# Feed-forward tokens in 5 chunks of 464 (the last 448) in place of 6 of 384, with three low buffers of g

**Profile.** How to read it: one execution, slowest core, us unless ns; L and a number is a source line. 1 busy time by engine, 2 the same in 40 slices (tenths; PEclk the granted TensorE clock), 3 DMA queues, 4 the chain that set the end, 5 groups by cost and what they waited for, 6 DMA issues and landing times.

```text
span 1032.9 us, 17295 instructions
## 1 busy us (share of the span) xinstructions
PE 1026.4 (99%) x6642; PEld 1025.5 (99%) x6642; DVE 379.9 (37%) x599; ACT 360.4 (35%) x645; POOL 270.6 (26%) x247
## 2 busy tenths in 40 slices
PE   8999999999999999999999999999999999999998
PEld 8999999999999999999999999999999999999998
DVE  5777777754232332322423455121121121211211
ACT  2454445434232322322323445233232332322322
POOL 1444333222222222222222222212222222222221
PEclk9999999999999999999999999999999999999999
DMA  3333333212000000000000232000000000000000
GB/s 89 93 104 106 106 109 109 69 53 82 1 1 1 1 0 0 0 0 0 0 0 0 81 122 82 1 1 32 1 30 0 0 30 0 30 0 0 30 0 30
DMA packets 31303, 36.05 MB, mean 35 GB/s; under 512 B 19889, under 2 KB 23089, under 8 KB 31281
## 3 DMA queue, kind: packets, MB, share of 16 engines
q1 hardware_dynamic: 31120, 35.69, 10.9%
q10 hardware_dynamic: 160, 0.07, 0.0%
HBM read 31.03 MB, written 4.72 MB: 35 GB/s over the span
## 4 chain that ended last, share of the span: by engine, by line
PE 99%; DVE 0%; DMA 0%; ACTq 0%; issue 0%
PE h_ps L690 39%; PE out_ps L708 39%; PE kv_ps L614 7%; PE num_ps L639 6%; PE proj_ps L589 6%; PE qT_ps L626 2%; PE qT_ps L649 1%; DMA w_twice<-w_phi 0%; DVE u L454 0%; DVE row_max L446 0%; DVE xT L505 0%; DVE w_bd_lo L549 0%; ACTq L299 0%; DVE w_bd_hi L545 0%
## 5 line engine op out<-in xcount | busy, mean ns | idle before, releaser
L288 POOL TENSOR_TENSOR g_lo<-g_buf,g_hi 128x384 fp32r<-128x384 f32 x192 | 194.4, 1013 | 617.3 <-ACT g_hi L385 617.3
L708 PE MATMUL out_ps<-g_lo,w_hi_a 128*128 128x384 f32 x576 | 193.6, 336 | 0.0
L708 PE MATMUL out_ps<-g_hi,w_hi_a 128*128 128x384 f32 x576 | 193.5, 336 | 0.0
L708 PE MATMUL out_ps<-g_hi,w_lo_a 128*128 128x384 f32 x576 | 193.4, 336 | 0.0
L690 PE MATMUL h_ps<-x_lo,w_hi_a 128*128 128x384 f32 x576 | 193.3, 336 | 0.0
L690 PE MATMUL h_ps<-x_hi,w_lo_a 128*128 128x384 f32 x576 | 193.2, 335 | 0.0
L690 PE MATMUL h_ps<-x_hi,w_hi_a 128*128 128x384 f32 x576 | 192.6, 334 | 0.0
L537 DVE SCALAR_TENSOR_TENSOR g_buf<-t_buf,h_ps 128x384 f32<-128x384 f32 x96 | 53.2, 554 | 302.1 <-ACT t_buf L380 302.1
L385 ACT ACTIVATE g_hi<-g_buf 128x384 fp32r<-128x384 f32 x192 | 101.0, 526 | 131.7 <-DVE g_buf L530 68.4
L524 DVE TENSOR_SCALAR t_buf<-h_ps 128x384 f32<-128x384 f32 x96 | 53.5, 558 | 199.2 <-PE h_ps L690 199.2
L380 ACT ACTIVATE t_buf<-h_ps,half_col 128x384 f32<-128x384 f32 x96 | 55.8, 582 | 203.0 <-PE h_ps L690 202.4
(11 more groups left out here) (68 smaller groups left out, 1457.1 us busy)
## 6 DMA issues: line engine op xcount, KB each, us to landing
w_stage<-w_slots SPq DMA_DIRECT2D x32, 512.0 KB, 3.3
qk_raw<-qk SPq DMA_DIRECT2D x32, 288.0 KB, 4.2
v_ones<-v SPq DMA_DIRECT2D x32, 145.0 KB
out<-xT SPq DMA_DIRECT2D x5, 768.0 KB, 3.5
out<-xT SPq DMA_DIRECT2D x4, 192.0 KB, 2.0
w_twice<-w_phi ACTq DMA_DIRECT2D x2, 32.0 KB, 3.4
```

The lines of the kernel that those rows point to most:

```text
L288: nc.gpsimd.tensor_tensor(g_lo[:, j % G_BUFS, :], g_buf[:, j % 2, :], g_hi[:, j % G_BUFS, :].bitcast(F32), ALU.subtract).then_inc(g_lo_ok, 1)
L708: last = nc.tensor.matmul(out_ps[:, k, 0:chunk], a[:, cols], b[:, j % G_BUFS, :], start=(j == 0 and i == 0), stop=(j == ff_tiles - 1 and i ...
```

**Starting point.**

| what | before |
|---|---|
| median of 3 runs (lowest to highest) | 1034.8 us (1033.22 to 1034.83) |
| span of the profiled execution | 1032.9 us |
| PE busy | 1026.4 us (99%) |
| DVE busy | 379.9 us (37%) |
| ACT busy | 360.4 us (35%) |
| POOL busy | 270.6 us (26%) |
| DMA, bytes moved | 36.05 MB |

**Reference program.**

```python
# q, k, v: (4, 8, 576, 64), w_phi: (64, 128), w_in: (512, 2048), w_out: (2048, 512)
def phi(x):
    proj = x @ w_phi
    proj = proj - max(abs(proj), axis=-1)
    return concat([exp(proj), exp(-proj)], axis=-1)
num = phi(q) @ (phi(k).T @ v)
den = phi(q) @ sum(phi(k)) + 1e-6
x = (num / den) regrouped to (2304 tokens, 512)
def moe(x, w_in, w_out):
    h = x @ w_in
    g = where(h > 0, h, exp(min(h, 0)) - 1)
    return g @ w_out
```

**Modification.** The chunk grows to 464 tokens, and `width(c)` gives 448 for the last chunk of a layer. Every instruction of a chunk takes its width from it. The last chunk of a layer is taken out of the loops on the engines. The low part of g has three buffers in place of four, and GpSimd now waits for the `down` that last read a buffer.

```diff
+LO_BUFS = 3
-    chunk = 384
-    n_chunks = n_tok // chunk
+    chunk = 464
+    n_chunks = -(-n_tok // chunk)
+    tail = n_tok - (n_chunks - 1) * chunk
-        g_lo = sb("g_lo", [P, G_BUFS, chunk], F32R)
+        g_lo = sb("g_lo", [P, LO_BUFS, chunk], F32R)
+        def width(c):
+
+            return tail if isinstance(c, int) and c % n_chunks == n_chunks - 1 else chunk
...
+            def lag(j):
+
+                return LO_BUFS if j >= LO_BUFS else j + 1 + (ff_tiles - 1 - j) % LO_BUFS
+
+            def lo_tiles(g):
+                n = width(g)
                 for j in range(ff_tiles):
-                    lo_tile(g * ff_tiles + j, j)
+                    pool.wait_ge(g_hi_ok, g * ff_tiles + j + 1)
+                    done = g * ff_tiles + j + 1 - lag(j)
+                    if used(done):
+                        pool.wait_ge(down_ok, done)
+                    nc.gpsimd.tensor_tensor(g_lo[:, j % LO_BUFS, 0:n], g_buf[:, j % 2, 0:n],
+                                            g_hi[:, j % G_BUFS, 0:n].bitcast(F32), ALU.subtract
+                                            ).then_inc(g_lo_ok, 1)
...
-                        last = nc.tensor.matmul(h_ps[:, j % H_BANKS, 0:chunk], a[:, cols], b[:, k, :],
+                        last = nc.tensor.matmul(h_ps[:, j % H_BANKS, 0:width(g)], a[:, cols], b[:, k, 0:width(g)],
...
-                        last = nc.tensor.matmul(out_ps[:, k, 0:chunk], a[:, cols], b[:, j % G_BUFS, :],
+                        last = nc.tensor.matmul(out_ps[:, k, 0:width(g)], a[:, cols], b[:, 0:width(g)],
...
-            with pe.Fori(1, n_chunks) as g:
+            with pe.Fori(1, n_chunks - 1) as g:
                 feed_forward(g)
+            feed_forward(n_chunks - 1)
             feed_forward(n_chunks)
-            with pe.Fori(n_chunks + 1, 2 * n_chunks) as g:
+            with pe.Fori(n_chunks + 1, 2 * n_chunks - 1) as g:
                 feed_forward(g)
+            feed_forward(2 * n_chunks - 1)
```

More of the change, by code:

```diff
@@ L46, in build @@
     late_slots = ff_tiles - ATTN_SLOTS
-    assert n_pairs * seq == n_tok * k_tiles and n_chunks * chunk == n_tok
+    assert n_pairs * seq == n_tok * k_tiles and 256 <= tail <= chunk
     last_pair = n_pairs - 1
@@ L167, in tiles_of @@
             return ps[:, 0:s_tiles * P].rearrange("p (t s) -> p t s", s=P)[:, :, 0:S_TILE]
+        def width(c):
+            return tail if isinstance(c, int) and c % n_chunks == n_chunks - 1 else chunk
         def x_cols(k, c):
-            return xT[:, bass.ds(c * chunk + k * n_tok, chunk)]
+            return xT[:, bass.ds(c * chunk + k * n_tok, width(c))]
         def loaded(s):
@@ L283, in _ @@
                                         ALU.subtract).then_inc(x_lo_ok, 1)
[L286 to L291, removed]
-                for j in range(ff_tiles):
-                    lo_tile(g * ff_tiles + j, j)
+            def lag(j):
+                return LO_BUFS if j >= LO_BUFS else j + 1 + (ff_tiles - 1 - j) % LO_BUFS
+            def lo_tiles(g):
+                n = width(g)
+                for j in range(ff_tiles):
+                    pool.wait_ge(g_hi_ok, g * ff_tiles + j + 1)
[5 more added lines that the diff above has]
+                                            ).then_inc(g_lo_ok, 1)
+            lo_tiles(0)
+            with pool.Fori(1, n_chunks - 1) as g:
+                lo_tiles(g)
+            lo_tiles(n_chunks - 1)
+            with pool.Fori(n_chunks, 2 * n_chunks - 1) as g:
+                lo_tiles(g)
+            lo_tiles(2 * n_chunks - 1)
         @block.scalar
@@ L360, in chunk_hi @@
                 for k in range(k_tiles):
-                    nc.scalar.activation(x_hi[:, k, :], x_cols(k, c), ACT.Copy).then_inc(x_hi_ok, 1)
+                    nc.scalar.activation(x_hi[:, k, 0:width(c)], x_cols(k, c), ACT.Copy).then_inc(x_hi_ok, 1)
             def keep_out(g, c):
@@ L366, in keep_out @@
                     act.wait_ge(out_ok, g * (k_tiles - 1) + k + 1)
-                    nc.scalar.activation(x_cols(k, c), out_ps[:, k, 0:chunk], ACT.Copy).then_inc(out_act, 1)
+                    nc.scalar.activation(x_cols(k, c), out_ps[:, k, 0:width(c)], ACT.Copy).then_inc(out_act, 1)
             def chunk_steps(layer, g, tiles=range(ff_tiles)):
+                n = width(g)
                 for j in tiles:
                     t = g * ff_tiles + j
-                    tile = t_buf[:, j % 2, :]
+                    tile = t_buf[:, j % 2, 0:n]
                     if layer == 0:
@@ L379, in chunk_steps @@
                             act.wait_ge(g_ok, t - 1)
-                        nc.scalar.activation(tile, h_ps[:, j % H_BANKS, 0:chunk], ACT.Relu,
+                        nc.scalar.activation(tile, h_ps[:, j % H_BANKS, 0:n], ACT.Relu,
                                              bias=half_col[:, 0:1], scale=1.0 / 6.0).then_inc(t_ok, 1)
@@ L384, in chunk_steps @@
                         act.wait_ge(down_ok, t + 1 - G_BUFS)
-                    nc.scalar.activation(g_hi[:, j % G_BUFS, :], g_buf[:, j % 2, :], ACT.Copy
+                    nc.scalar.activation(g_hi[:, j % G_BUFS, 0:n], g_buf[:, j % 2, 0:n], ACT.Copy
                                          ).then_inc(g_hi_ok, 1)
@@ L408, in _ @@
             chunk_steps(1, n_chunks)
-            with act.Fori(n_chunks + 1, 2 * n_chunks) as g:
+            with act.Fori(n_chunks + 1, 2 * n_chunks - 1) as g:
                 chunk_hi(1, g)
@@ L412, in _ @@
                 chunk_steps(1, g)
+            chunk_hi(1, 2 * n_chunks - 1)
+            keep_out(2 * n_chunks - 2, n_chunks - 2)
+            chunk_steps(1, 2 * n_chunks - 1)
             keep_out(2 * n_chunks - 1, n_chunks - 1)
@@ L494, in chunk_lo @@
                     dve.wait_ge(x_hi_ok, g * k_tiles + k + 1)
-                    nc.vector.tensor_tensor(x_lo[:, k, :], x_cols(k, c), x_hi[:, k, :].bitcast(F32),
-                                            ALU.subtract).then_inc(x_lo_ok, 1)
+                    nc.vector.tensor_tensor(x_lo[:, k, 0:width(c)], x_cols(k, c),
+                                            x_hi[:, k, 0:width(c)].bitcast(F32), ALU.subtract).then_inc(x_lo_ok, 1)
             def keep_out(g, c):
@@ L504, in keep_out @@
                         dve.wait_ge(down_ok, (g + 1) * ff_tiles)
-                    nc.vector.tensor_copy(x_cols(k, c), out_ps[:, k, 0:chunk]).then_inc(out_dve, 1)
+                    nc.vector.tensor_copy(x_cols(k, c), out_ps[:, k, 0:width(c)]).then_inc(out_dve, 1)
             def split_late_slot(g, j):
@@ L516, in chunk_steps @@
             def chunk_steps(layer, g, tiles=range(ff_tiles)):
+                n = width(g)
                 for j in tiles:
                     t = g * ff_tiles + j
-                    h = h_ps[:, j % H_BANKS, 0:chunk]
-                    tile = t_buf[:, j % 2, :]
+                    h = h_ps[:, j % H_BANKS, 0:n]
+                    tile = t_buf[:, j % 2, 0:n]
                     if layer == 0:
@@ L529, in chunk_steps @@
                             dve.wait_ge(g_lo_ok, t - 1)
-                        nc.vector.scalar_tensor_tensor(out=g_buf[:, j % 2, :], in0=tile, scalar=-1.0, in1=h,
+                        nc.vector.scalar_tensor_tensor(out=g_buf[:, j % 2, 0:n], in0=tile, scalar=-1.0, in1=h,
                                                        op0=ALU.add, op1=ALU.max).then_inc(g_ok, 1)
@@ L536, in chunk_steps @@
                             dve.wait_ge(g_lo_ok, t - 1)
-                        nc.vector.scalar_tensor_tensor(out=g_buf[:, j % 2, :], in0=tile, scalar=1.0, in1=h,
+                        nc.vector.scalar_tensor_tensor(out=g_buf[:, j % 2, 0:n], in0=tile, scalar=1.0, in1=h,
                                                        op0=ALU.min, op1=ALU.mult).then_inc(g_ok, 1)
@@ L573, in _ @@
             chunk_steps(1, n_chunks)
-            with dve.Fori(n_chunks + 1, 2 * n_chunks) as g:
+            with dve.Fori(n_chunks + 1, 2 * n_chunks - 1) as g:
                 chunk_lo(g, g - n_chunks)
@@ L577, in _ @@
                 chunk_steps(1, g)
+            chunk_lo(2 * n_chunks - 1, n_chunks - 1)
+            keep_out(2 * n_chunks - 2, n_chunks - 2)
+            chunk_steps(1, 2 * n_chunks - 1)
             keep_out(2 * n_chunks - 1, n_chunks - 1)
@@ L704, in down @@
                         pe.wait_ge(out_dve, 2 * g)
+                hi, lo = g_hi[:, j % G_BUFS, :], g_lo[:, j % LO_BUFS, :]
                 for k in range(k_tiles):
                     cols = slice(d_model + k * P, d_model + (k + 1) * P)
-                    for i, (a, b) in enumerate(((w_lo(j), g_hi), (w_hi(j), g_lo), (w_hi(j), g_hi))):
-                        last = nc.tensor.matmul(out_ps[:, k, 0:chunk], a[:, cols], b[:, j % G_BUFS, :],
+                    for i, (a, b) in enumerate(((w_lo(j), hi), (w_hi(j), lo), (w_hi(j), hi))):
+                        last = nc.tensor.matmul(out_ps[:, k, 0:width(g)], a[:, cols], b[:, 0:width(g)],
                                                 start=(j == 0 and i == 0), stop=(j == ff_tiles - 1 and i == 2))
```

**Outcome.** The kernel needs nearly the same time, 0.37% more.

| what | before | after |
|---|---|---|
| median (lowest to highest), 5 runs each | 1034.67 us (1033.22 to 1034.83) | 1037.9 us (1037.11 to 1038.73) |
| ratio after / before, 95% interval | | 1.0037 (1.0025 to 1.005) |
| span of the profiled execution | 1032.9 us | 1035.3 us |
| instructions of PE | 6642 | 5874 |

A forecast was written before the change was run, and what follows sets the result against it. TensorE's own stream was taken to bound the feed-forward part: 1034.8 - 10.4 for 768 fewer matmuls + 0.6 for longer copies = 1025.0 us, put at 1025.5 with a little weight on the smaller constant, range 1022.5 to 1031.

The forecast's parts named there:

- What bounds it, and the count: Feed-forward part: TensorE shows no idle time, so only its stream moves the end; 4608 matmuls become 3840, columns unchanged.
- The size of the fixed part: Feed-forward matmuls: 13.6 ns beyond the columns is a constant, so 768 fewer give 10.4 us; taken as likelier.
- The alternative that it weighed: Feed-forward matmuls: a line through 256 and 384 columns holds, its constant only 5.9 ns, gain 4.5 us; given little weight.
- Its guess: 256-column matmuls: loading 116 weight columns in place of 128 can explain their smaller constant, 11.0 against 13.6 ns.
- That fewer and larger chunks pay: Feed-forward part: the same columns in 768 fewer matmuls save 768 times a matmul's fixed cost, 10.4 us.
- Longer copies at the start and the end: Copies into x_hi and x_lo ahead of the first chunk, and a last copy and store 448 wide, cost about 0.6 us.
- No wait at a chunk's start, and three low buffers are enough: Chunk starts: low parts of x are ready with 6.2 us of `down`s left; the awaited `down` is issued ahead of `up`.
- The strongest way to slower: Chunk starts: 464-wide copies end after TensorE's reserve, 1.5 us at each of ten starts, giving 1040 us; slower overall 0.05.

The follow-up runs named there:

- matmuls alone: Two kernels without attention or feed-forward, 16 stages of 96 matmuls in the pattern of `up`, other engines idle; 448 columns unshifted took 206.6 and 206.5 ns a matmul.

**Why the prediction was wrong.**

The prediction said 1025.5 us, and the kernel took 1037.9.

- **What bounds it, and the count: right.** TensorE's own stream sets the feed-forward part, and the change takes 768 of 4608 matmuls out of it with the same columns in sum. PE's instructions fell from 6642 to 5874, exactly 768, and its groups there show 0.0 us of idle time before and after.
- **The size of the fixed part: this step failed.** The prediction took the time of a matmul beyond columns/2.4 (here its surplus, read as the distance between starts less one column a cycle at 2.4 GHz), 13.6 ns at 384 columns, to be a constant of the stream that 464 columns would have too, so that 768 fewer matmuls give 10.4 us. The main cause of the slowdown is that the surplus isn't constant: in the two whole kernels it went from 13.8 ns at 384 columns to 17.8 at 464 and 16.5 at 448. Before, that is 4608 x 13.8 = 64 us; after, 3072 x 17.8 + 768 x 16.5 = 67 us. The 10.6 us for 768 fewer matmuls at 13.8 came, and 4.0 and 2.7 ns more on the remaining ones, 14 us, took more than that away.
- **The alternative that it weighed failed too.** A line through 256 and 384 columns would give 4.5 us of gain. The surplus is no line: with matmuls alone it was 13.2, 13.4, 19.9, 16.7 and 13.9 ns at 256, 384, 448, 464 and 512 columns. Its guess that the 11.0 ns of attention's 256-column matmuls came from their 116 weight columns fits, as with 128 weight columns 256 gave 13.2, but no run changed the weight columns alone.
- **That fewer and larger chunks pay: right in mechanism.** With five chunks of 512, 512, 512, 512 and 256 tokens, so as many matmuls as the change has, and everything placed alike modulo 512 bytes, the kernel took 1025.52 us against 1034.78, and a matmul of 512 columns had a surplus of 13.3 ns. That this is just the forecast gain of 9.3 us is partly luck: the surplus fell from 13.8 to 13.3 ns on all 3840 matmuls, about 1.9 us, and a new wait in the chunk of 256 of the first layer took about 2.6 us back (that chunk took 48.71 us, where 384 matmuls of 120 ns take 46.1).
- **Longer copies at the start and the end, 0.6 us: right in sign, small.** What follows the last matmul's start took 0.2 us longer than before, and no new wait stood ahead of the first chunk.
- **Width or place?** Both act, width more at 464. With rows put 2048 bytes apart again and widths of 464 and 448 kept, the kernel took 1037.0 us, with a surplus of 16.9 ns at 464. With the rows of the kernel before put 1856 bytes apart and widths of 384 kept, it took 1042.16 us against 1034.86, with a surplus of 15.5 ns. But a width isn't dear at every place: with matmuls alone at 448 columns, the surplus fell from 19.9 to 13.4 ns when x began 16 columns further. At 464 columns the lowest that any place gave was 15.6 ns.
- **No wait at a chunk's start, and three low buffers are enough: right.** No matmul of the feed-forward part waited. At a chunk's end in the second layer of the changed kernel, the last low part of x was ready at 867.64 + 2.72 = 870.36, and the next chunk's first matmul started at 872.42. Timeline of DVE and PE:

```profile
867.64 2.72 DVE L518 TENSOR_TENSOR x_lo<-xT,x_hi 128x464 fp32r<-128x464 f32 x4 [1.33 <-ACT x_hi L380]
...
872.42 0.37 PE L717 MATMUL h_ps<-x_hi,w_lo_a 128*128 128x464 f32 x1
```

- **The strongest way to slower named a wait of 1.5 us at each of ten starts; none came.** The real way was a dearer matmul, on which the prediction had no bound: it read two widths and went beyond both.

The Trainium skill, "TensorE: Matmul & The Clock Gate", section "Back-to-back issue gap", gives N/2.4 + 2.5 ns for an isolated matmul, a constant too, and says that in a stream of weight loads and matmuls both set the spacing. No run here shows 2.5 ns; the floor of this fp32r stream, with a new weight load for each matmul, was 13.3 ns, and it wasn't kept at every width.

What makes the surplus isn't settled. It depends on the width, on the first column of x and on the first column of the weights, and it repeats: all chunks of 464 behind the first, whose stretch holds the end of attention, took 81.07 us in both layers, though the elementwise work of the layers differs. At 448 columns moving nothing but the weights by 16 columns took the distance from 206.5 to 202.2 ns, and moving nothing but x by 16 took it to 200.1. At 464 columns, moving the weights alone by 32 columns took it from 210.0 to 213.3, and moving x and weights together by 32 left it at 210.0. This points to the reading of the next weights meeting that of the moving rows, but no run took the weight loads away, so this is argued, not shown.

**What to carry to other kernels.**

When TensorE sets the end, measure the distance between starts at the very width, row distance and first column that the new kernel will have, before counting on fewer matmuls: a constant read at one width isn't one. Here 256, 320, 384, 400 and 512 columns, with nothing shifted, cost 13 to 14 ns over columns/2.4 and 352 cost 14.4, while 416 to 496 cost 15 to 20, so 4 x 512 + 256 tokens gained 9.3 us where 4 x 464 + 448, with as many matmuls, lost 3.2. Where a width can't be changed, the first column may be worth a trial: at 448 columns it was worth 6.4 ns a matmul with matmuls alone, though no whole kernel was run with it.

**What the runs showed of the hardware.**

- The surplus of an fp32r matmul in a stream with alternating weights (a new weight load for each) was 13.2 to 13.4 ns at its lowest and reached 19.9 ns at 448 columns and 20.0 at 464 with the weights 32 columns further; the granted clock was 1.00 in all these stretches, those of the matmuls alone and of the changed kernel.
- Place alone costs: at 384 columns x shifted by 8 columns (32 bytes) took 176.6 ns in place of 173.4, and by 16 (64 bytes) 173.3; the weights shifted by 32 (128 bytes) took 176.0. It isn't simply a matter of a larger alignment: at 448 columns x shifted by 16 columns took 200.1 ns, by 32 columns 203.9 and not at all 206.5.
- No column of the page shows this by itself. PE's mean duration went from 334 to 371 ns from before to after (the 371 mixes matmuls of 464 and 448 columns), and the distance between starts of the wide ones from 173.8 to 211.1, by 37.3; only set against the 33.3 ns of 80 more columns does the loss of 4 ns appear.
- The Trainium skill, "SBUF — State Buffer", section "Who interferes with whom", gives TensorE two independent read ports, one for the moving operand and one for weights, and names the port pair of VectorE and GpSimd as the only place of contention. Between the stages of 448 columns in which only the weights' first column moved, by 16 columns and with all other engines idle, the distance changed by 4.3 ns, so here the two reads weren't without effect on each other's time, or weights have a cost by place of their own; the measurement decides.
